# Expert tiles of 240 tokens, second product by row blocks, paced filler products, output stored by banks

## The chip, the cores and the metric

One core of a Trainium2 chip. The metric is the device time of the program in microseconds. The kernel uses TensorE (PE) for products, VectorE (DVE), ScalarE (ACT) and GpSimd (POOL) for the rest, and the queues of SyncE (SP), ScalarE and GpSimd to issue DMAs. Everything is float32; the large products are made of three products of rounded parts (`fp32r`).

## The reference

```python
B, H, S, D = 4, 8, 768, 48          # attention with a decaying state
for t in range(S):
    cur = einsum('bhd,bhe->bhde', u[None] * kt, vt)
    y[:, :, t] = einsum('bhd,bhde->bhe', rt, state + cur)
    state = wt[:, :, :, None] * state + einsum('bhd,bhe->bhde', kt, vt)
x = y.transpose(0, 2, 1, 3).reshape(3072, 384)

do_compute = x @ w_skip > 0         # MoE: 8 experts, top 1, some tokens skip it
logits = xc @ w_gate; e_idx = argmax(logits); gate_w = softmax(logits)[e_idx]
for e in range(8):
    h = maximum(xc[mask] @ w1[e], 0)            # 384 -> 1024
    y[mask] = gate_w[mask, None] * (h @ w2[e])  # 1024 -> 384
x[do_compute] = xc + y

h = x @ w_in                         # 384 -> 2048
return (h * clip(h + 3, 0, 6) / 6) @ w_out      # 2048 -> 384
```

## The kernel before

The program has five stages, one behind the other, each engine with an instruction list of its own and semaphores between them. `ready(eng, sem, n)` waits until item n of a producer is done, and `free(eng, sem, n, depth)` until a buffer of that depth is free for item n. A semaphore named `x_done` counts what its name says: `gy_done` the second products, `delta_done` the scaled results, `hl_done` the low parts of h, `w1l_done` and `w2l_done` the low parts of the weights.

**Attention** works on 24 units (4 batches of 6 blocks of 128 tokens). Each unit's result is stored twice, to `xa_dram` and `xb_dram`, and its logits are kept.

**Routing** plans the expert tiles. A chain of small VectorE operations (`link`, each waiting for the one before by the semaphore `chain`) finds each token's expert, counts tokens (`COUNT` and `RANK` are products on TensorE), rounds each expert's count up to whole tiles of `SL` = 256 slots, and gives each token a slot: a tile number `til_i` and a place `pos_i`. One-hot matrices `pos_oh`, `val_first` and `vals` go through TensorE (`table`, line 1133) and come out as token numbers by slot: `TAB0` for the first two tiles (`idx_first`), `TAB` for all (`idx_tab`). While TensorE has nothing to do it multiplies the identity by itself (`fill(n)`, line 1118; each product is two matmul instructions). GpSimd turns the counts into the number of tiles (`ntiles`) and each tile's expert (`etab`). SP waits for these and for the stored attention output, then loads w1 and w2 of the first expert. GpSimd gathers the rows of the first two tiles by indirect DMA, then their gates.

**Expert tiles** run in a loop over `tiles`. For each, TensorE does the first product (h transposed, 8 blocks of 128 features by 256 tokens, into four PSUM banks `HP`), transposes the next tile's rows (`transpose_g`, line 1154), and does the second product: for each of the 8 feature blocks f, for both row blocks i of 128 tokens, into the banks `GY[i]` (384 columns). Each product is `three_part`: high by high, high by low, low by high (lines 1158 to 1160). ScalarE makes the high parts (`w_hi`, `h_hi`, `xg_hi`) and VectorE the low parts; VectorE also scales by the gates (`delta`, line 817). GpSimd adds the tokens' old values and scatters the rows to `xb_dram`. SP loads w2 of a tile once w2 of the last tile is split, and w1 of the next once w1 is split.

**Handover.** The last tile isn't read back from memory. The first 512 tokens of `xb_dram` are transposed by TensorE into three banks `TP_FIRST`, and the last tile's rows that fall among them are added by products with `in_group` (one-hot by token), d_hi and d_lo, row block by row block.

**Final product** has 6 groups of 512 tokens. For each of 16 blocks f there are 9 matmuls into `FP`, a chain ACT, DVE, ACT, DVE (relu, product, g_hi, g_lo) and 9 matmuls into the three output banks `OP`, two blocks behind. At the end of a group ScalarE (banks 0 and 1) and VectorE (bank 2) scale the output into `o_sb`, and SP stores 768 KB.

## Time and profile before

| what | value |
|---|---|
| median of 3 timed runs | 725.02 us (724.1 to 725.04) |
| profiled execution, own time | 726.03 us |
| profiled execution, span (first to last instruction) | 724.0 us |
| mean granted TensorE clock | 0.992 of 2.4 GHz |
| TensorE matmul, busy | 698.4 us, 96% of the span |
| VectorE, ScalarE, GpSimd, busy | 442.5, 288.9 and 157.4 us |
| first matmul of the expert tiles | 179.27 us |
| first matmul of the final product's first group | 326.97 us |
| last matmul ends | 718.96 us |

Times are microseconds from the first instruction. In the profile a busy TensorE is not TensorE at its peak: matmuls overlap, and one of 256 columns is shown 0.28 us long though the next starts 0.12 us behind it. What counts is the distance between starts. The clock column is 1.00 for 2.4 GHz and 0.50 for 1.2 GHz.

### The profile page before, as it was taken

What the parts mean: (1) busy time and instruction counts of PE and PEld (TensorE: products, weight loads), DVE (VectorE), ACT (ScalarE), POOL (GpSimd) and SP (SyncE); (2) the same over time, 40 slices, a digit from 0 to 9 for tenths busy, and PEclk for the clock granted to TensorE, in tenths of its full rate; (3) what the DMA queues carried; (4) which work ended last, traced back from release to release, by engine and by line L of the source; (5) the groups of instructions that cost most, each with busy time, mean ns of one, the idle gap of its engine ahead of it and who ended that gap; (6) DMA issues with size and microseconds to landing.
All of it is one profiled execution on the core that took longest, in us unless ns stands there. A gap on an engine that the chain in (4) does not pass through costs nothing.

```text
span 724.0 us, 14109 instructions
## 1 busy us (share of the span) xinstructions
PE 698.4 (96%) x5013; PEld 604.0 (83%) x5013; DVE 442.5 (61%) x619; ACT 288.9 (40%) x529; POOL 157.4 (22%) x200
## 2 busy tenths in 40 slices
PE   6989898989999999999999999999999999999997
PEld 5877777779999999987888888888888888888885
DVE  5999999875788888887564334433543443354332
ACT  1324242412655555556444333433333343333332
POOL 8544444312455555530000000000000000000000
PEclk9999999998999999999999999999999999999999
DMA  8988887117566655535341200400040030001001
GB/s 338 338 310 301 293 289 284 67 67 281 180 224 223 221 219 217 214 122 153 102 87 55 33 0 0 87 0 0 0 87 0 0 75 12 0 0 43 1 1 43
DMA packets 56350, 89.93 MB, mean 124 GB/s; under 512 B 35394, under 2 KB 42238, under 8 KB 51076
## 3 DMA queue, kind: packets, MB, share of 16 engines
q1 hardware_dynamic: 46272, 74.03, 30.7%
q10 hardware_dynamic: 7236, 9.67, 3.8%
q0 software_dynamic: 2816, 5.88, 2.3%
q8 instruction: 16, 0.26, 0.1%
q14 instruction: 10, 0.08, 0.0%
HBM read 73.07 MB, written 17.32 MB: 125 GB/s over the span
## 4 chain that ended last, share of the span: by engine, by line
PE 83%; DVE 10%; issue 3%; DMA 1%; ACT 1%; ACTq 0%; POOL 0%; DVEq 0%; SPq 0%; PEldq 0%; POOLq 0%
PE psum L1158 24%; PE psum L1160 24%; PE psum L1159 24%; PE psum L1090 3%; DVE attention L635 3%; DVE attention L654 2%; DVE attention L671 2%; PE psum L1118 2%; DVE attention L662 1%; DMA attention<-wrkv_dram 1%; PE psum L1154 1%; PE psum L1039 1%; PE psum L1133 1%; PE psum L1102 1%; PE psum L1049 1%
## 5 line engine op out<-in xcount | busy, mean ns | idle before, releaser
L849 DVE SCALAR_TENSOR_TENSOR last<-last,psum 128x512 f32<-128x512 f32 x96 | 66.0, 688 | 145.1 <-ACT last L986 145.1
L986 ACT ACTIVATE last<-psum,three 128x512 f32<-128x512 f32 x96 | 66.2, 689 | 151.2 <-PE psum L1160 151.2
L1158 PE MATMUL psum<-xT_hi,wm_hi 128*128 128x512 f32 x288 | 112.1, 389 | 0.6 <-DVE xT_lo L834 0.6
L1160 PE MATMUL psum<-xT_hi,wm_lo 128*128 128x512 f32 x288 | 112.1, 389 | 0.0
L1159 PE MATMUL psum<-xT_lo,wm_hi 128*128 128x512 f32 x288 | 112.0, 389 | 0.0
L1158 PE MATMUL psum<-g_hi,wm_hi 128*128 128x512 f32 x288 | 112.0, 389 | 0.0
L1159 PE MATMUL psum<-g_lo,wm_hi 128*128 128x512 f32 x288 | 112.0, 389 | 0.0
L1160 PE MATMUL psum<-g_hi,wm_lo 128*128 128x512 f32 x288 | 112.0, 389 | 0.0
L853 DVE TENSOR_TENSOR g_lo<-last,g_hi 128x512 fp32r<-128x512 f32 x96 | 66.5, 693 | 67.3 <-ACT g_hi L989 67.3
L989 ACT CAST g_hi<-last 128x512 fp32r<-128x512 f32 x96 | 59.7, 622 | 75.2 <-DVE last L849 75.2
L1158 PEld LDWEIGHTS psum<-xT_hi,wm_hi 128*128 128x128 f32 x288 | 54.1, 188 | 12.2 <-issue 1.0
L1160 PEld LDWEIGHTS psum<-xT_hi,wm_lo 128*128 128x128 f32 x288 | 54.1, 188 | 11.4
L1160 PEld LDWEIGHTS psum<-g_hi,wm_lo 128*128 128x128 f32 x288 | 54.0, 188 | 11.3
L1159 PEld LDWEIGHTS psum<-g_lo,wm_hi 128*128 128x128 f32 x288 | 54.1, 188 | 11.2
L1158 PEld LDWEIGHTS psum<-g_hi,wm_hi 128*128 128x128 f32 x288 | 54.0, 188 | 11.2
L1159 PEld LDWEIGHTS psum<-xT_lo,wm_hi 128*128 128x128 f32 x288 | 54.0, 188 | 11.1
L1158 PE MATMUL psum<-xg_hi,w_hi 128*128 128x256 f32 x192 | 54.6, 284 | 0.0
L1159 PE MATMUL psum<-xg_lo,w_hi 128*128 128x256 f32 x192 | 54.4, 283 | 0.0
L1160 PE MATMUL psum<-xg_hi,w_lo 128*128 128x256 f32 x192 | 54.3, 283 | 0.0
L494 POOL TENSOR_TENSOR attention<-attention 128x256 f32<-128x256 f32 x48 | 36.7, 768 | 35.3 <-PE psum L1049 20.9
L801 DVE TENSOR_TENSOR w_lo<-experts,w_hi 128x768 fp32r<-128x768 f32 x32 | 41.0, 1280 | 4.9 <-ACT w_hi L958 4.7
L1158 PE MATMUL psum<-w_hi,h_hi 128*128 128x384 f32 x128 | 43.4, 339 | 0.0
(154 smaller groups left out, 1181.9 us busy)
## 6 DMA issues: line engine op xcount, KB each, us to landing
experts<-w_in_dram SPq DMA_DIRECT2D x17, 1536.0 KB, 6.6
attention<-wrkv_dram SPq DMA_DIRECT2D x24, 1024.0 KB, 5.4
attention<-wrkv_dram SPq DMA_DIRECT2D x24, 260.0 KB, 3.0
last<-wm_in_dram SPq DMA_DIRECT2D x16, 384.0 KB, 3.3
xa_dram<-attention ACTq DMA_DIRECT2D x24, 192.0 KB, 2.3
xb_dram<-attention ACTq DMA_DIRECT2D x24, 192.0 KB, 2.5
out_dram<-last SPq DMA_DIRECT2D x6, 768.0 KB, 3.7
x_in<-xb_dram SPq DMA_DIRECT2D x60, 64.0 KB, 2.3
```

Of the source, the lines that this page charges most:

```text
L494: ins = nc.gpsimd.tensor_tensor(rk[s][:, 2 * i:2 * i + 2, :], r_raw[s][:, 2 * i:2 * i + 2, :], k_raw[s][:, 2 * i:2 * i + 2, :], ALU.mult)
L635: nc.vector.tensor_tensor_scan(flat(rest[c % 3])[:, ::-1], w_raw[s][:, 1:PAIRS * Q + 1][:, ::-1], flat(last1)[:, ::-1], 0.0, ALU.mult, ALU ...
L654: nc.vector.tensor_tensor_scan(flat(lead[q]), w_raw[s][:, 0:PAIRS * Q], flat(linit[q]), 0.0, ALU.mult, ALU.add).then_inc(lead_done, 1)
L801: nc.vector.tensor_tensor(w2_lo[:, blk, :], w2_raw[:, blk, :], w2_hi[:, blk, :].bitcast(F32), ALU.subtract).then_inc(w2l_done, 1)
L849: nc.vector.scalar_tensor_tensor(out=g6[i], in0=rel[i], scalar=6.0, in1=FP[i], op0=ALU.min, op1=ALU.mult).then_inc(g6_done, 1)
L853: nc.vector.tensor_tensor(g_lo[:, i, :], g6[i], g_hi[:, i, :].bitcast(F32), ALU.subtract).then_inc(glo_done, 1)
L986: nc.scalar.activation(rel[i], FP[i], ACT.Relu, bias=three[:, 0:1]).then_inc(rel_done, 1)
L989: nc.scalar.copy(g_hi[:, i, :], g6[i]).then_inc(ghi_done, 1)
L1090: ins = pe.matmul(YP[outs, x, j * P:(j + 1) * P], v_sb[s][:, h * HP2:(h + 1) * HP2], att[q][:, h, :], start=(c == 0), stop=(j == 1), skip_ ...
L1158: pe.matmul(dst, a_hi, b_hi, start=first, stop=False)
L1159: pe.matmul(dst, a_hi, b_lo, start=False, stop=False)
L1160: return pe.matmul(dst, a_lo, b_hi, start=False, stop=last)
```

## The change

- **Tiles of at most 240 tokens.** `ROOM` = 240. A tile still has 256 slots in memory, but only 240 are filled: an expert's count is rounded up to multiples of 240 (by a float scaling and a conversion to integer, with at least one tile for expert 0, `least`), and a token's slot number s becomes s + 16 x floor(s / 240). The first product runs on 240 columns; the second product keeps its shapes.
- **First weights ahead.** SP loads w1 and w2 of expert 0 as soon as attention has read its buffers. ScalarE casts w1 directly behind its exponential. In the loop SP loads the next tile's w1 and then its w2.
- **Paced fills.** Fills are tied to steps of the VectorE chain (`pace(step, n)`: wait for the step, then n fills) instead of standing in two long runs.
- **Second table in halves.** `til_oh` and `vals` are made in two halves, and TensorE takes each as it comes.
- **Row-block order.** The second product does all of row block 0, then all of row block 1, and `gy_done` counts row blocks. A delta waits for its own block. The first product of a tile starts with two of three parts of the low input.
- **Handover.** All d_hi products come first, then all d_lo; GpSimd's last additions wait until the d_lo are made.
- **Output by banks.** In the last group the last two blocks are ordered (0,14) (1,14) (0,15) (1,15) (2,14) (2,15), pairs of bank and block. Each bank is scaled and stored on its own, 256 KB each.

```diff
-TILES = (N + E * (SL - 1)) // SL
+ROOM = 240
+TILES = (N + E * (ROOM - 1)) // ROOM
...
-FAR = 8192.0
+FAR = 1000.0
+MID = (ROOM - 1) / 2
...
-            def load_w1(t, e):
-                ready(sp, w1l_done, t * KD + (-1))
+            def load_w1(e):
                 sp.dma_start(w1_raw, w1_in[bass.ds(e, 1)].rearrange("o p (k f) -> (o p) k f", k=KD)).then_inc(w1_in_s, 16)
 
-            def load_w2(t, e):
-                ready(sp, w2l_done, t * QH + (-1))
+            def load_w2(e):
...
-            for s in range(RAW):
-                sp.wait_ge(x_out[s], 32 * UNITS // RAW + 32)
-            load_w1(0, expert(0))
-            with sp.Fori(0, tiles) as t:
-                load_w2(t, expert(t))
-                load_w1(t + 1, expert(t + 1))
+            ready(sp, y_done, UNITS - 1)
+            ready(sp, dv_done, UNITS - 1)
+            load_w1(0)
+            load_w2(0)
+            tiles = tiles_used(sp)
+            last = ahead_of_last(sp)
+            with sp.Fori(0, last) as t:
+                e = expert(t + 1)
+                ready(sp, w1l_done, t * KD + (KD - 1))
+                load_w1(e)
+                ready(sp, w2l_done, t * QH + (QH - 1))
+                load_w2(e)
+            ready(sp, w1l_done, last * KD + (KD - 1))
+            load_w1(expert(last + 1))
...
-            store_group(GROUPS - 1)
-            sp.wait_ge(o_out, 16 + 16 * GROUPS)
+            for k in range(KD):
+                sp.wait_ge(end_done[k], 1)
+                sp.dma_start(out[k * P:(k + 1) * P, (GROUPS - 1) * GT:GROUPS * GT], o_sb[:, k, :]).then_inc(o_out, 16)
+            sp.wait_ge(o_out, 16 * GROUPS + 16 * KD)
...
+            pool.wait_ge(dlo_done, SB)
             sums(last)
...
+            link(nc.vector.tensor_scalar(far, far, -MID / ROOM, None, ALU.add))
             dve.wait_ge(ex_done, 1)
             link(nc.vector.reduce_sum(gate, ex, X))
             dve.wait_ge(count_done, 1)
-            link(nc.vector.tensor_scalar(up_i, COUNT, float(SL - 1), None, ALU.add))
-            link(nc.vector.tensor_scalar(room_i, up_i, 8, 8, ALU.arith_shift_right, ALU.logical_shift_left))
-            link(nc.vector.tensor_copy(room, room_i))
+            link(nc.vector.tensor_scalar(up_i, COUNT, 1.0 / ROOM, MID / ROOM, ALU.mult, ALU.add))
+            link(nc.vector.scalar_tensor_tensor(out=room, in0=up_i, scalar=float(ROOM), in1=least[:],
+                                                op0=ALU.mult, op1=ALU.max))
...
-            link(nc.vector.tensor_tensor(slot_i, slot, far, ALU.add))
+            link(nc.vector.scalar_tensor_tensor(out=at_i, in0=slot, scalar=1.0 / ROOM, in1=far, op0=ALU.mult, op1=ALU.add))
+            link(nc.vector.scalar_tensor_tensor(out=slot_i, in0=at_i, scalar=float(SL - ROOM), in1=slot,
+                                                op0=ALU.mult, op1=ALU.add))
...
+            half = UNITS // 2
+            for i in (0, half):
+                u = slice(i, i + half)
+                link(nc.vector.tensor_tensor(til_oh[:, u], down(til_i[:, u], half, COLS), along(iota_p[:, 0:COLS], half, COLS),
+                                             ALU.is_equal))
+                nc.vector.tensor_tensor(vals[:, u], til_oh[:, u], down(tokv[:, u], half, COLS), ALU.mult).then_inc(vals_done, 1)
...
-                ready(dve, gy_done, t)
                 ready(dve, keep_done, t)
                 ready(dve, yg_done, t * SB + (-1))
                 for i in range(SB):
+                    ready(dve, gy_done, t * SB + i)
...
+                dve.wait_ge(o_out, g * 16 + 16)
+                if not ahead:
+                    dve.wait_ge(part_done, 4)
+                    nc.vector.tensor_scalar(o_sb[:, 1, :], OP[1], 1.0 / 6.0, None, ALU.mult).then_inc(end_done[1], 1)
+                    return
+                split_x(g + 1)
...
+            def w1_part(t):
+                act.wait_ge(w1_in_s, t * 16 + 16)
+                for k in range(KD):
+                    nc.scalar.copy(w1_hi[:, k, :], w1_raw[:, k, :]).then_inc(w1h_done, 1)
+
+            w1_part(0)
...
+                if not ahead:
+                    act.wait_ge(part_done, 3)
+                    nc.scalar.activation(o_sb[:, 0, :], OP[0], ACT.Copy, scale=1.0 / 6.0).then_inc(end_done[0], 1)
+                    act.wait_ge(part_done, 6)
+                    nc.scalar.activation(o_sb[:, 2, :], OP[2], ACT.Copy, scale=1.0 / 6.0).then_inc(end_done[2], 1)
+                    return
+                split_x(g + 1, TP, lambda k: ready(act, xt_done, g * KD + k))
...
-            fill(8)
+            def pace(step, n):
+
+                pe.wait_ge(chain, step)
+                fill(n)
+
+            fill(3)
+            pace(3, 1)
+            pace(4, 1)
+            pe.wait_ge(dif_done, 1)
+            fill(1)
+            for step in (5, 6, 7, 8):
+                pace(step, 1)
+            fill(1)
             pe.wait_ge(oneh_done, 1)
...
-            fill(19)
-
-            def table(dst, v, between):
...
+            for step in range(13, 16):
+                pace(step, 1)
+            pe.wait_ge(ecmp_done, 1)
+            fill(1)
+            for step in range(16, 23):
+                pace(step, 2 if step == 17 else 1)
             pe.wait_ge(first_done, 1)
-            table(TAB0, val_first, 1).then_inc(tab0_done, 1)
+            fill(3)
...
+            fill(1)
+            pe.wait_ge(tables0, 1)
+            fill(5)
+            for i in range(UNITS):
+                if i % (UNITS // 2) == 0:
+                    pe.wait_ge(vals_done, i // (UNITS // 2) + 1)
+                ins = piece(TAB, vals, i)
+            ins.then_inc(tab_done, 1)
+            for k in range(2):
+                ready(pe, w1l_done, k)
+                fill(3)
...
-                ready(pe, xgl_done, t * 2 + 1)
+                ready(pe, xgl_done, t * 2)
                 for f in range(K1):
                     if f % HB == 0:
                         free(pe, hl_done, t * QH + f // HB, QH)
                     for k in range(KD):
+                        if f == 0 and k == 2:
+                            ready(pe, xgl_done, t * 2 + 1)
                         c = slice(f * P, (f + 1) * P)
-                        ins = three_part(HP[f // HB][:, (f % HB) * SL:(f % HB + 1) * SL], w1_hi[:, k, c], w1_lo[:, k, c],
-                                         xg_hi[:, k, :], xg_lo[:, k, :], k == 0, k == KD - 1)
+                        ins = three_part(HP[f // HB][:, (f % HB) * SL:(f % HB) * SL + ROOM], w1_hi[:, k, c], w1_lo[:, k, c],
+                                         xg_hi[:, k, 0:ROOM], xg_lo[:, k, 0:ROOM], k == 0, k == KD - 1)
...
-                free(pe, delta_done, t * SB + (SB - 1), SB)
-                for f in range(K1):
-                    if f % HB == 0:
-                        ready(pe, w2l_done, t * QH + f // HB)
-                        ready(pe, hl_done, t * QH + f // HB)
-                    for i in range(SB):
-                        c = slice(i * P, (i + 1) * P)
+                for i in range(SB):
+                    free(pe, delta_done, t * SB + i, SB)
+                    c = slice(i * P, (i + 1) * P)
+                    for f in range(K1):
+                        if i == 0 and f % HB == 0:
+                            ready(pe, w2l_done, t * QH + f // HB)
+                            ready(pe, hl_done, t * QH + f // HB)
                         ins = three_part(GY[i], h_hi[:, f, c], h_lo[:, f, c], w2_hi[:, f, :], w2_lo[:, f, :],
                                          f == 0, f == K1 - 1)
-                ins.then_inc(gy_done, 1)
-
+                    ins.then_inc(gy_done, 1)
...
+                if ahead:
+                    out_block(g, K2 - 2)
+                    out_block(g, K2 - 1)
+                else:
+                    for k, f in ((0, K2 - 2), (1, K2 - 2), (0, K2 - 1), (1, K2 - 1), (2, K2 - 2), (2, K2 - 1)):
+                        out_part(g, f, k).then_inc(part_done, 1)
...
+            for part, split_done in ((d_hi, dhi_done), (d_lo, dlo_done)):
+                for i in range(SB):
+                    pe.wait_ge(split_done, i + 1)
+                    final = part is d_lo and i == SB - 1
+                    for k in range(KD):
+                        ins = pe.matmul(TP_FIRST[k], part[:, i, k * P:(k + 1) * P], in_group[:, i, :], start=False,
+                                        stop=final, skip_group_check=True)
+                        if final:
+                            ins.then_inc(tp_done, 1)
```

## Rows read from the trace of the kernel before

**Rows 1.** The page's first line.

```profile
span 724.0 us, 14109 instructions
```

**Rows 2.** Busy time by stage; columns named in the first line, x counts instructions.

```profile
core 0: us, PE busy (x) PEld busy (x) DVE busy (x) ACT busy (x) POOL busy (x), PEclk, DMA share, GB/s
...
153.00:179.20 26.20, 23.48 (x163) 23.10 (x163) 18.58 (x42) 4.98 (x9) 6.07 (x11) 0.81 0.51 190
179.20:320.40 141.20, 141.20 (x1010) 141.20 (x1010) 113.07 (x134) 79.17 (x113) 74.24 (x90) 1.00 0.57 206
...
326.90:719.00 392.10, 391.99 (x1728) 324.20 (x1728) 168.21 (x245) 149.19 (x234) 0.00 (x0) 1.00 0.14 33
```

**Rows 3.** Timeline of routing: start, us, engine, line, operation, [idle before, releaser].

```profile
162.47 3.56 DVE L766 TENSOR_TENSOR pos_oh<-routing,iota_p 128x768 fp32r<-128x768 int32 x4
163.18 0.34 SPq L401 DMA_DIRECT2D experts<-w_in_dram  x1
...
168.15 0.16 DVE L771 TENSOR_SCALAR idx_first<-psum 128x4 uint32<-128x4 f32 x1 [1.68 <-PE psum L1133]
...
169.26 1.29 POOL L556 DMA_INDIRECT experts<-xa_dram,idx_first  x1 [7.69 <-DVE idx_first L771]
...
169.76 2.94 ACT L943 CAST w_hi<-experts 128x1024 fp32r<-128x1024 f32 x3 [1.29 <-DMA experts<-w_in_dram]
170.85 3.47 PE L1133 MATMUL psum<-vals,pos_oh 128*128 128x42 f32 x24 [0.89 <-DVE vals L774]
...
171.84 3.50 DVE L790 TENSOR_TENSOR w_lo<-experts,w_hi 128x1024 fp32r<-128x1024 f32 x3 [1.04 <-ACT w_hi L943]
...
179.27 0.56 PE L1158 MATMUL psum<-xg_hi,w_hi 128*128 128x256 f32 x1
```

**Rows 4.** Products by width: the page's group, then timeline and durations (min/median/max).

```profile
L1158 PE MATMUL psum<-xg_hi,w_hi 128*128 128x256 f32 x192 | 54.6, 284 | 0.0
...
180.04 0.28 PE L1159 MATMUL psum<-xg_lo,w_hi 128*128 128x256 f32 x1
180.16 0.28 PE L1160 MATMUL psum<-xg_hi,w_lo 128*128 128x256 f32 x1
...
164.55 0.81 PE L1133 MATMUL psum<-val_first,pos_oh 128*128 128x4 f32 x6
...
158.44 0.49 PE L1124 MATMUL psum<-routing,before 128*128 128x192 f32 x2
...
L1133 PE MATMUL psum<-vals,pos_oh x24: 267/267/383, 170.8 to 173.9; 128*128 128x42 f32 x24
```

**Rows 5.** Timeline of the last tile and the handover.

```profile
309.55 0.94 DVE L801 TENSOR_TENSOR w_lo<-experts,w_hi 128x768 fp32r<-128x768 f32 x1
...
312.05 0.42 PE L1158 MATMUL psum<-w_hi,h_hi 128*128 128x384 f32 x1
...
312.30 0.69 DVE L804 SCALAR_TENSOR_TENSOR h_lo<-psum,h_hi 128x512 fp32r<-128x512 f32 x1 [0.34 <-ACT h_hi L960]
...
322.15 2.30 DVE L823 TENSOR_TENSOR d_lo<-delta,d_hi 128x384 fp32r<-128x384 f32 x2
...
323.36 0.50 PE L1232 MATMUL psum<-in_group,d_hi 128*128 128x512 f32 x1 [1.43 <-DVE d_lo L823]
...
325.09 0.39 PE L1233 MATMUL psum<-in_group,d_lo 128*128 128x512 f32 x1
```

**Rows 6.** DMA issues (median us to landing) of two windows, and TensorE's clock.

```profile
experts<-w_in_dram SPq DMA_DIRECT2D x3, 1536.0 KB, 6.6
...
experts<-xa_dram,idx_first POOLq DMA_INDIRECT x2, 3.1
...
172.90:179.20 6.30, 6.30 (x32) 0.50 0.54 180
```

**Rows 7.** The tail's evacuation, its store, and the page's 192 KB store.

```profile
719.00 1.08 ACT L995 ACTIVATE last<-psum 128x512 f32<-128x512 f32 x2 [4.05 <-PE psum L1160]
...
out_dram<-last SPq DMA_DIRECT2D x1, 768.0 KB, 3.5
...
xa_dram<-attention ACTq DMA_DIRECT2D x24, 192.0 KB, 2.3
```

More of the change, by code:

```diff
@@ L46 @@
 SCANNED = CLEARED + 1
-FILLED = SCANNED + 3 + 2 + 1 + 4
+FILLED = SCANNED + 4 + 2 + 1 + 1 + 4
 CONSTS = FILLED + 3
@@ L184, in build @@
         up_i = rt.take(E).bitcast(I32)
-        room_i = rt.take(E).bitcast(I32)
         room = rt.take(E)
@@ L189, in build @@
         slot = rt.take(UNITS)
+        at_i = rt.take(UNITS).bitcast(I32)
         slot_i = rt.take(UNITS).bitcast(I32)
@@ L339, in build @@
         yf_done = sem("yf_done")
+        part_done = sem("part_done")
+        end_done = [sem(f"end_done{k}") for k in range(KD)]
         oa_done = sem("oa_done")
@@ L436, in store_group @@
                 sp.dma_start(out[:, bass.ds(g * GT, GT)].rearrange("(a p) n -> p a n", p=P), o_sb).then_inc(o_out, 16)
-            sp.wait_ge(sc_out, ahead_of_last(sp) * (16 * SB) + 16)
+            sp.wait_ge(sc_out, last * (16 * SB) + 16)
             sp.sem_inc(sp_turns, 1)
@@ L474, in _ @@
             nc.gpsimd.memset(last1[:, :, P:Q], 1.0).then_inc(consts, 1)
-            for t in (ident[:], before[:], zrow[:]):
+            nc.gpsimd.memset(least[:, 0:1], float(ROOM)).then_inc(consts, 1)
+            for t in (ident[:], before[:], zrow[:], least[:, 1:E]):
                 nc.gpsimd.memset(t, 0.0).then_inc(consts, 1)
@@ L796, in _ @@
             x_part(0)
+            tiles = tiles_used(dve)
             with dve.Fori(0, tiles) as t:
@@ L938, in x_part @@
                     nc.scalar.copy(xg_hi[:, k0:k1, :].rearrange("p k t -> p (k t)"), GX[i]).then_inc(xgh_done, 1)
-            def w1_part(t):
-                act.wait_ge(w1_in_s, t * 16 + 16)
-                for k in range(KD):
-                    nc.scalar.copy(w1_hi[:, k, :], w1_raw[:, k, :]).then_inc(w1h_done, 1)
             def keep(t):
                 nc.scalar.copy(x_keep[:, bass.ds((t % 2) * SB, SB), :], xg).then_inc(keep_done, 1)
-            w1_part(0)
             x_part(0)
+            tiles = tiles_used(act)
             for i in range(SB):
@@ L1124, in _, with piece @@
             pe.matmul(RANK, before[:], oneh.rearrange("p e i -> p (e i)"), start=False, stop=True).then_inc(rank_done, 1)
-            fill(19)
-            def table(dst, v, between):
-                for i in range(UNITS):
-                    if i % CH == 0:
-                        if i:
-                            fill(between)
-                        pe.wait_ge(pos_done, i // CH + 1)
-                    ins = pe.matmul(dst, pos_oh[:, i, :], v[:, i, :], start=(i == 0), stop=(i == UNITS - 1))
-                return ins
-            pe.wait_ge(first_done, 1)
-            table(TAB0, val_first, 1).then_inc(tab0_done, 1)
+            for step in range(13, 16):
[4 more added lines that the diff above has]
+                pace(step, 2 if step == 17 else 1)
+            pe.wait_ge(first_done, 1)
+            fill(3)
+            def piece(dst, v, i):
+                return pe.matmul(dst, pos_oh[:, i, :], v[:, i, :], start=(i == 0), stop=(i == UNITS - 1))
+            for i in range(UNITS):
+                if i % CH == 0:
+                    if i:
+                        fill(1)
+                    pe.wait_ge(pos_done, i // CH + 1)
+                ins = piece(TAB0, val_first, i)
+            ins.then_inc(tab0_done, 1)
             pe.wait_ge(gate_done, 1)
             pe.transpose(GATE, gate, ident[:]).then_inc(gateT_done, 1)
-            fill(8)
-            pe.wait_ge(vals_done, 1)
-            table(TAB, vals, 0).then_inc(tab_done, 1)
-            fill(3)
+            fill(1)
+            pe.wait_ge(tables0, 1)
+            fill(5)
+            for i in range(UNITS):
+                if i % (UNITS // 2) == 0:
[5 more added lines that the diff above has]
+                fill(3)
             tiles = tiles_used(pe)
@@ L1162, in _ @@
             transpose_g(0)
-            fill(6)
+            fill(5)
             pe.wait_ge(gate_sb_done, 1)
@@ L1227, in _ @@
             pe.sem_inc(pe_turns, 1)
-            for i in range(SB):
-                pe.wait_ge(dlo_done, i + 1)
-                for k in range(KD):
-                    c = slice(k * P, (k + 1) * P)
-                    pe.matmul(TP_FIRST[k], d_hi[:, i, c], in_group[:, i, :], start=False, stop=False, skip_group_check=True)
-                    ins = pe.matmul(TP_FIRST[k], d_lo[:, i, c], in_group[:, i, :], start=False, stop=(i == SB - 1),
-                                    skip_group_check=True)
-                    if i == SB - 1:
-                        ins.then_inc(tp_done, 1)
+            for part, split_done in ((d_hi, dhi_done), (d_lo, dlo_done)):
[7 more added lines that the diff above has]
+                            ins.then_inc(tp_done, 1)
             with pe.Fori(0, GROUPS - 1) as g:
```

33 lines of the change are left out of this document (11 added, 22 removed).

## The prediction

> **What bounds the kernel now.** I read the span first [rows 1], then a table of busy time by stage [rows 2]. The stages are 153 us of attention, 26.2 us of routing, 141.2 us of expert tiles, 6.5 us of handover, 392 us of final product, and 5 us of tail. In the expert tiles and in the final product TensorE is busy for the whole stretch (141.20 of 141.20; 391.99 of 392.10). There only fewer or cheaper matmuls help, and a faster helper engine gives nothing. In routing, handover and tail TensorE is waiting or doing filler products, and the end is set by chains through the other engines. So I cost four places separately: routing, the tiles, the handover, the tail. Attention and the body of the final product keep their instructions, so they keep their time.
>
> The span is 724.0 us, the profiled execution 726.03 us, the median of the three timed runs 725.02 us. I sum savings on the profiled one and take the same savings off the median, which is 1.0 lower.
>
> **Tile count.** The price of the tiles hangs on their number. The reference's inputs with its default seed give 194, 234, 156, 201, 198, 219, 156 and 156 tokens to the eight experts (counted by evaluating the reference in numpy). The largest is 234, under 240, so both kernels make 8 tiles; the 192 first-product matmuls of one kind [rows 4] are 8 x 24, so before makes 8.
>
> **The tiles.** In the first product each tile has 8 x 3 x 3 = 72 matmuls with 256 moving columns. Two neighbours start 0.12 us apart [rows 4]. That makes 8.64 of the 141.2 / 8 = 17.65 us of a tile; the second product and six transposes are the rest. In the final product 1728 matmuls of 512 columns fill 391.99 us [rows 2], 0.2268 us each. From 256 to 512 columns that is 0.1068 us, one column a cycle at 2.4 GHz, so 16 columns less are 0.0067 us and the interval becomes 0.1133. That gives 576 x 0.0067 = **3.84 us**.
> Bounds: matmuls of only 4 columns with 128 weight columns start (0.81 - 0.25) / 5 = 0.112 us apart [rows 4]. That is the floor which a weight load sets here; it lies just below 0.1133. If the cost at 240 fell to it, the gain is 4.8 us; if the interval at 256 is itself already set by something other than columns, it is 0. I take 3.84, because 240 lies next to 256, which with 512 gives one column a cycle.
> The Trainium skill ("TensorE: Matmul & The Clock Gate", section "Back-to-back issue gap") gives N/2.4 + 2.5 ns, an estimate of 109.2 ns at 256 columns and 102.5 at 240; its section "LDWEIGHTS (loading the stationary operand)" gives P/1.2, 106.7 ns for 128 weight columns. By the two together the weight load would bind at 240, and the estimate of the gain would be 2.5 ns x 576 = 1.4 us and the time 716.3. The trace disagrees with the first figure (120 measured at 256), which is why the sum goes by rows.
>
> Row-block order of the second product: matmuls, widths and count stay. It needs all four banks of h and all of w2 in its first half. The last h_lo of the last tile ends at 312.30 + 0.69 = 312.99 and the product starts at 312.05 [rows 5]. Under the old order its bank is used after 36 matmuls, under the new after 18, at 312.05 + 3.12 = 315.17. So 2.2 us are left and nothing stalls; shorter first products take 0.5 us of that at most. If the cover were gone each tile would pay the overshoot once. Next late would be the first-weight split of the following tile: VectorE's work of a tile fills 113.07 / 8 = 14.1 of 17.65 us [rows 2] and would still fit 17.17. SP's order in the loop is the same as before (w1, then w2, each after the split that frees its buffer), and GpSimd's queue keeps its order. The deltas are now released one by one. The first finds VectorE still in in_group, an operation ahead in its queue, and runs right behind it, in time that it now idles before the deltas. The reordered waits of ScalarE (the second product's end asked at the top of the loop) name the same event. Cost: 0.
>
> **Routing.** Now: the position table gives idx_first at 168.15. The gathers are issued from 169.26 on, behind both weight loads, the first of them issued at 163.18 [rows 3]. The casts and splits of w1 run 169.76 to 175.34 [rows 3]. The second table runs on TensorE from 170.85, at a clock that falls from 1.00 to 0.50 (2.4 to 1.2 GHz) at 172.9, after 0.85 us of idle; then come fill, six transposes, and fill, in one queue, each instruction at 0.213 us instead of 0.11. The first tile starts at 179.27, two matmuls of it still at 1.2 GHz [rows 3, 6].
> What the change does, step by step:
> - w1 and w2 of expert 0 are issued when the last y is done, about 152.4. At 6.6 us a load [rows 6] w1 is in by about 159, when ScalarE has nothing to do; its three casts (2.94 us) are over by 162. The loads run beside the last writes of xa and xb, for which nobody waits before 168.
> - The chain on VectorE: one operation more on far, one more for slot_i, one less for room, each about 0.2 us (idx_first, as small, is busy 0.16 [rows 3]). Net 0.2 us; pos_oh then ends at 166.03 + 0.2 = 166.25.
> - The first table: before, 19 fills held TensorE until 164.5 and the table ended about 168.0, 2 us behind pos_oh. Now 3 fills stand ahead of it, and its last six products (0.67 us) follow pos_oh: done at about 167.1, idx_first 167.25 to 167.4, 0.9 earlier.
> - The second table's inputs in two halves: 4 operations of about 0.65 us (now two of 1.21) from 167.4: done at 170.0. The table's second half on TensorE then needs 12 x 0.112: 171.4.
> - The w1 split starts at 170.0 and, at 3.50 us, ends 173.5 (175.34 before); idx_tab 173.75.
> - TensorE: 3 fills, a wait for the second split (172.4), 3 fills: 173.05. The gathers are issued 0.95 us behind idx_first (169.26 behind 168.31), at 168.4 and 170.0; with nothing else on the queues they take 3.1 us [rows 6]: landed 171.5 and 173.1. Transposes to 173.9, xg_hi to 174.5, xg_lo to 175.2. First tile at **175.3**.
> The gates go early too: their keep is needed only for the first w2 split behind. So 4.0 us, and 0.2 for the first matmuls, of which two still run at half the clock now: **4.2 us**. The paced fills cost nothing by themselves: each is shorter than the steps it follows, and where it overshoots, the tables wait for VectorE anyway. What they buy is the clock. Bound below: everything from the second table on at 1.2 GHz as now; then the 12 products, 6 fills and 6 transposes take twice as long, the start is about 178, and the gain 1.3. Bound above: transposes wait for nothing but the split; the gain is 5.
>
> **Handover.** Now: 12 transposes of x_in end at about 321.9, then 1.43 us of waiting, under it two deltas, d_hi, and two d_lo of 1.15 us while GpSimd adds; 12 matmuls from 323.36 [rows 5]. After: the first delta and its d_hi lie under the product. The second delta ends 321.45, its d_hi 322.0. The d_lo pair runs without GpSimd's adds beside it. A 768-column w_lo takes 0.94 us when alone [rows 5], so 384 are about 0.55: done 322.1 and 322.7. TensorE goes straight from the transposes into six d_hi products (321.8 to 323.16) and six d_lo (to 324.5). The first of three banks is finished by the tenth of the twelve, started at 321.8 + 9 x 0.227 = 323.84. Now it is the eighth, started at 325.09 [rows 5]. What follows it (xT_hi, xT_lo, first matmul) is unchanged, so **1.25 us**. Bounds: 0.7 if d_lo stays at 1.19 each, 1.6 at most. GpSimd's adds and last scatters start 0.7 later, but the add is faster and the blocks of wm that wait for them are used many microseconds on.
>
> **Tail.** Now ScalarE evacuates two banks from 719.00 to 720.08, then one store of 768 KB takes 3.5 us [rows 7]. After, banks 0 and 1 are done three and two products of three matmuls (2.04 and 1.36 us) ahead of the end, and stored under it. Left is one activation (0.60) and a store of 256 KB. The nearest store, 192 KB, takes 2.3 us in the busier attention stage [rows 7]; I take 2.2. So 0.48 + 1.3 = **1.8 us**, bounds 1.2 and 2.0. The new order wants the last block of g 0.68 us sooner. Its chain (activation, product, cast, split, 0.69 + 0.69 + 0.62 + 0.69 with hand-overs, 2.9 us) has 2.04 + 1.36 = 3.4 us of products over it, so nothing waits.
> At the start GpSimd has two memsets more (0.2 us); TensorE's warm-up behind them ends ahead of the first keys and hides it.
>
> **Sum.** 4.2 + 3.84 + 1.25 + 1.8 = 11.1 us. 726.0 becomes 714.9, the median 725.0 becomes **713.9**.
>
> **Rivals.**
> - *TensorE stays at 1.2 GHz in routing, or the gathers land late* (15%): routing gives 1.3 instead of 4.2, 716.8. For it: the clock fell twice here, the second time in the middle of products [rows 6]. Against: an idle stretch lies a little before each fall (0.89 us before the second table [rows 3]), and pacing fills those up.
> - *A weight load takes over just under 256 columns, so 240 cost as much* (8%): 717.7, or between that and the forecast where it takes over half way. For it: the floor of 0.112 lies only 0.008 under 0.120. The rule of the Trainium skill's section on LDWEIGHTS, above, is this rival at its half-way point.
> - *The new order stalls the second product*, half a microsecond a tile (4%): 717.9. Against: the 2.2 us.
> - *Slower: under 256 columns an fp32r product no longer runs one column a cycle* (6%). The fp32 products of 192 columns here start 0.163 us apart, 2 cycles a column [rows 4]; at that price 240 columns are about 0.203 us, the tiles grow by 576 x 0.083 = 47.8 us instead of shrinking by 3.84, and the time is 765. It decides from an interval of 0.1328 on (the other 7.3 us, divided by 576, above 0.120). For it: the trace has no fp32r product between 42 and 256 columns, and those of 4 and 42 sit on the floor of the weight load. Against: from 4 to 42 columns the duration grows from 251 to 267 ns, 38 cycles for 38 columns.
> - *A ninth tile* (2%), if the inputs timed aren't those counted: 17.1 us more, 731.
> The forecast itself has 65%, with its own range 712 to 716.
>
> **Numbers.** A measurement tells about 0.2% (1.5 us) from no change. All cases but the last two are faster: faster 0.91, same 0.01, slower 0.08. The range from 711.3 to 717.9 holds the forecast, the cold clock, the unchanged interval and the stall, and leaves out the two slow cases and the outer ends.
>
> **What would show it.** First-product matmuls 0.113 us apart and their first start near 175.3; the clock row at 1.00 through routing; d_lo near 0.55 us; no idle of TensorE in the tiles; a last store under 2.4 us. The forecast is wrong if the 240-column interval is above 0.12, or if TensorE waits within a tile.

## The result and the profile after

The kernel after takes 720.35 us (median of 6 runs, 718.06 to 721.38), the kernel before 725.03 us on the same chip (6 runs, 724.07 to 726.37). The ratio is 0.9928, interval [0.9913, 0.9943]. It is faster, but by 4.7 us and not by 11.1, and 720.35 lies above the range that ended at 717.9.

The profiled execution is the shortest of the six, 718.06 us. So its trace can't show what makes the others longer, and that was half of the question. First the page's first line, its group for the first product, and the table of busy time by stage (columns as in [rows 2]), all of the kernel after.

```profile
span 716.0 us, 14067 instructions
...
L1210 PE MATMUL psum<-xg_hi,w_hi 128*128 128x240 f32 x192 | 52.8, 275 | 0.4 <-DVE xg_lo L799 0.4
...
166.60:176.90 10.30, 10.30 (x49) 10.24 (x49) 6.41 (x9) 0.17 (x1) 5.39 (x4) 0.50 0.44 129
179.07:315.80 136.73, 136.73 (x1009) 136.69 (x1010) 119.07 (x136) 79.95 (x114) 79.32 (x90) 1.00 0.58 208
321.00:712.60 391.60, 391.60 (x1728) 324.12 (x1728) 168.82 (x245) 149.69 (x234) 2.44 (x2) 1.00 0.14 34
```

The timeline gives the stages in each trace. The columns are us. Attention, the loop over the tiles and the final product each end here where their last product starts; routing and the handover are what lies between, and the tail is what follows.

```
kernel        attention  routing   loop    handover  final   tail   span
before         153.98     25.29   141.01     6.69   391.60   5.42   723.99
after          153.11     25.96   136.45     5.46   391.58   3.44   716.00
difference      -0.87     +0.67    -4.56    -1.23    -0.02  -1.98    -7.99
```

The tiles, the handover and the tail pay. Routing, whose instructions the change rearranged most, costs more. The 0.87 us of attention can't be put down to an edit: the profiled run of before was 1.0 above its median (726.03 against 725.02), and the kernel with the tiles alone, whose attention is that of before, ends it at 152.98 in its trace.

Routing, in the timeline of after (start, us, engine, line, operation, idle before and releaser):

```profile
151.50 0.34 SPq L403 DMA_DIRECT2D experts<-w_in_dram  x1
...
159.13 2.94 ACT L954 CAST w_hi<-experts 128x1024 fp32r<-128x1024 f32 x3 [3.77 <-DMA experts<-w_in_dram]
...
166.44 0.16 DVE L787 TENSOR_SCALAR idx_first<-psum 128x4 uint32<-128x4 f32 x1 [0.64 <-PE psum L1174]
...
168.81 5.29 PE L1174 MATMUL psum<-vals,pos_oh 128*128 128x44 f32 x24
173.94 2.91 PE L1145 MATMUL psum<-ident 128*128 128x128 f32 x12
176.63 0.96 PE L1206 MATMUL psum<-ident,experts 128*128 128x128 f32 x6
...
179.07 0.37 PE L1210 MATMUL psum<-xg_hi,w_hi 128*128 128x240 f32 x1 [0.36 <-DVE xg_lo L799]
```

The early load, the early casts and the early idx_first are there: 166.44 against 168.15 [rows 3], of which 0.87 comes from attention. But from 166.6 to 176.9 the granted clock is 0.50, the lower level of 1.2 GHz, for 10.3 us where before had 3.4 and 6.8 in two pieces. The 24 products of the second table take 5.29 us, 0.213 apart, against 3.47 [rows 3], and six fills (twelve instructions) and six transposes stand behind them in the same queue. The first tile starts at 179.07 instead of 179.27.

Tiles, handover and tail of after, from the timeline:

```profile
196.23 0.27 PE L1210 MATMUL psum<-xg_hi,w_hi 128*128 128x240 f32 x1
...
204.29 0.82 PE L1206 MATMUL psum<-ident,experts 128*128 128x128 f32 x6
...
316.58 1.22 DVE L841 TENSOR_TENSOR d_lo<-delta,d_hi 128x384 fp32r<-128x384 f32 x2
...
316.92 1.64 PE L1293 MATMUL psum<-in_group,d_hi 128*128 128x512 f32 x6
318.40 1.54 PE L1293 MATMUL psum<-in_group,d_lo 128*128 128x512 f32 x6
...
711.63 2.31 SPq L475 DMA_DIRECT2D out_dram<-last  x3
...
out_dram<-last SPq DMA_DIRECT2D x3, 256.0 KB, 2.0
```

The 72 first products of the second tile run from 196.23 to 204.29: 8.06 / 72 = 0.1119 us each, against 0.120 [rows 4]. The two d_lo together take 1.22 us against 2.30, and the twelve products follow the transposes without the wait of 1.43 [rows 5]. The stores of 256 KB land in 2.0 us (median of three), the one of 768 KB in 3.5 [rows 7].

### The profile page after: what moved, and what is told of

It is laid out like the page before. It is cut to its first block, busy times and chain, and to the rows that moved or that the text cites. A ratio compares the mean times of both kernels' runs of the same rounds, so it can differ in the third digit from the quotient of the medians.

```text
span 716.0 us, 14067 instructions
## 1 busy us (share of the span) xinstructions
PE 693.3 (97%) x5011; PEld 597.8 (83%) x5011; DVE 446.7 (62%) x622; ACT 289.2 (40%) x529; POOL 168.6 (24%) x202
## 4 chain that ended last, share of the span: by engine, by line
PE 83%; DVE 10%; issue 4%; POOL 1%; ACT 1%; ACTq 0%; DVEq 0%; POOLq 0%
PE psum L1210 24%; PE psum L1212 24%; PE psum L1211 24%; PE psum L1117 3%; DVE attention L648 3%; DVE attention L667 2%; DVE attention L684 2%; DVE attention L675 1%; PE psum L1174 1%; PE psum L1066 1%; PE psum L1145 1%; PE psum L1206 1%; PE psum L1129 1%; PE psum L1076 1%; PE psum L1047 1%
## 5 line engine op out<-in xcount | busy, mean ns | idle before, releaser
L1211 PEld LDWEIGHTS psum<-xT_lo,wm_hi 128*128 128x128 f32 x288 | 54.1, 188 | 11.1
L1210 PE MATMUL psum<-xg_hi,w_hi 128*128 128x240 f32 x192 | 52.8, 275 | 0.4 <-DVE xg_lo L799 0.4
L1212 PE MATMUL psum<-xg_hi,w_lo 128*128 128x240 f32 x192 | 52.7, 275 | 0.0
L1211 PE MATMUL psum<-xg_lo,w_hi 128*128 128x240 f32 x192 | 52.7, 274 | 0.0
L819 DVE TENSOR_TENSOR w_lo<-experts,w_hi 128x768 fp32r<-128x768 f32 x32 | 46.9, 1466 | 3.5 <-ACT w_hi L981 3.2
L506 POOL TENSOR_TENSOR attention<-attention 128x256 f32<-128x256 f32 x48 | 39.9, 836 | 31.8 <-PE psum L1076 19.4
```

What stands on the lines that cost most here:

```text
L506: ins = nc.gpsimd.tensor_tensor(rk[s][:, 2 * i:2 * i + 2, :], r_raw[s][:, 2 * i:2 * i + 2, :], k_raw[s][:, 2 * i:2 * i + 2, :], ALU.mult)
L819: nc.vector.tensor_tensor(w2_lo[:, blk, :], w2_raw[:, blk, :], w2_hi[:, blk, :].bitcast(F32), ALU.subtract).then_inc(w2l_done, 1)
L1210: pe.matmul(dst, a_hi, b_hi, start=first, stop=False)
L1211: pe.matmul(dst, a_hi, b_lo, start=False, stop=False)
L1212: return pe.matmul(dst, a_lo, b_hi, start=False, stop=last)
```

## The experiments

### First set: which parts pay, and is the result repeated

**after once more.** No edit.

> The changed kernel once more, for a second trace and more times. Its profile showed TensorE at 1.2 GHz for 10.2 us of routing and the first tile at 179.1 instead of the forecast 175.3. Theory A (the clock of routing is what was missed): executions with a higher mean clock are the shorter ones, 715 to 718 us, and the median stays near 720. Theory B (something outside routing, that differs between executions): the time does not go with the clock, and the trace shows another stage longer than in the first trace.

Measured: 720.1 us (717.94 to 721.41), ratio 0.9931 [0.9917, 0.9944]; the trace repeats the first one (span 715.91, 10.2 us at 1.2 GHz). The single runs show an order that I had not expected. With mean granted clocks of 0.990 and 0.993 they took 717.9 to 719.3 us, with 0.998 they took 720.9, 721.3 and 721.4. The executions in which TensorE is slowed less are longer. A cold clock can't be all that is missing.

**The tiles alone.** The kernel before, with the 240-token tiles and what belongs to them in the plan:

```
+ROOM = 240
+TILES = (N + E * (ROOM - 1)) // ROOM
-  HP[f // HB][:, (f % HB) * SL:(f % HB + 1) * SL]
+  HP[f // HB][:, (f % HB) * SL:(f % HB) * SL + ROOM]
```

> The kernel before with the 240-token tiles alone. In the changed kernel's trace the 240-column matmuls start 0.112 us apart instead of 0.120. If that holds here: 576 x 0.0083 = 4.8 us off, a ratio of 0.9934, 720.3 us. If the interval were 0.1133 as forecast, 3.84 us. If the time that the tiles save is lost in routing (one chain operation more, another clock phase): under 3 us.

Measured: 723.63 us, 0.9982 [0.9963, 1.0002], in two clusters: six runs from 720.8 to 721.9 and six from 725.4 to 727.4, five microseconds apart. The profiled one is of the lower: loop 137.50 instead of 141.01 us. The clock doesn't tell the clusters apart: it is 0.991 to 0.995 in both. So the cheaper tiles can be had, and in half of the executions something takes all of it back. In the profiled one a scatter (GpSimd's indirect store of a tile's rows) takes from issue to landing, in the median:

```profile
xb_dram<-experts,to_col POOLq DMA_INDIRECT x15, 2.8
```

**After with tiles of 256.** `ROOM = 256`.

> The changed kernel with ROOM = 256, so tiles as wide as before and everything else changed. Theory C: a tile lasts 17.6 us; 4.8 us are given back where nothing waits, and less than 1 us where GpSimd's loop is what binds: 720.5 to 723 us, median 722, with a smaller spread than the changed kernel. Rival D (the row-block order makes the waits): the same spread and waits, 724 us.

Measured: 722.15 us, 0.9958 [0.9944, 0.9972]. Its trace has the same routing as that of after (26.00 and 25.96) and a loop of 140.81 against 136.45: 4.36 us for the width alone.

**After with the fills of before** (8, 19, 8, 3 and 6 in place of the paced ones):

```
-            fill(3)
-            pace(3, 1)
...
+            fill(8)
```

> The changed kernel with the filler products of the kernel before (8, 19, 8, 3 and 6 in runs, no pacing). Theory A (pacing lets the clock fall, since paced TensorE does less in routing): this is faster than the changed kernel, by up to 3 us, 717 us. Rival (the fill makes no difference, both fall to 1.2 GHz somewhere in routing): 720 us. If pacing does help: slower, 722 to 723 us.

Measured: 721.89 us, 0.9948 [0.9935, 0.9961]. The trace says more than the time: routing is 2.85 us *shorter* than in after (23.11), with 3.4 us less at 1.2 GHz, and the kernel is longer all the same, as the loop takes 142.11 us and the handover 6.57.

**After with expert 0's weights loaded and cast where before has it:**

```
+            for s in range(RAW):
+                sp.wait_ge(x_out[s], 32 * UNITS // RAW + 32)
+            sp.wait_ge(plan, 3)
             load_w1(0)
```

> The changed kernel with expert 0's weights loaded where the kernel before loads them, and cast behind the gates. Theory A: the first tile waits for w1's low part at about 175.3 plus what the paced fills add, so routing is 0 to 2 us longer, 720 to 722 us. Rival (the early load disturbs the last stores of attention and so the chain): 1 us faster or more, 719 us.

Measured: 721.29 us, 0.9936 [0.9924, 0.9949]; routing 23.14, loop 141.52, handover 6.54. Here the first tile starts at 176.1, three microseconds earlier than in after, and the span is 3.2 us longer. This trace shows what the shortest execution of after hides. The waits of TensorE from routing to handover (line waited for: us in total, times, longest), the scatters' landing time in the loop, and the timeline of the first scatter and of one full tile:

```profile
PE psum L1209 <- DMA experts<-xa_dram,from_col: 3.2, 6, 0.9
...
PE psum L1287 <- DMA x_in<-xb_dram: 0.9, 1, 0.9
...
xb_dram<-experts,to_col POOLq DMA_INDIRECT x14, 6.7
...
202.13 1.12 POOL L610 DMA_INDIRECT xb_dram<-experts,to_col  x1 [0.30 <-issue]
202.41 0.33 SPq L406 DMA_DIRECT2D experts<-w_in_dram  x1
...
256.39 1.55 POOL L610 DMA_INDIRECT xb_dram<-experts,to_col  x1 [0.17 <-POOL experts L604]
257.08 0.33 SPq L406 DMA_DIRECT2D experts<-w_in_dram  x1
258.25 0.99 POOL L610 DMA_INDIRECT xb_dram<-experts,to_col  x1 [0.30 <-issue]
265.06 0.31 POOL L567 COPY to_col<-idx_tab 128x1 uint32 x2 [5.83 <-DMA xb_dram<-experts,to_col]
267.60 1.00 POOL L571 DMA_INDIRECT experts<-xa_dram,from_col  x1 [0.86 <-POOL from_col L567]
...
274.42 1.55 POOL L610 DMA_INDIRECT xb_dram<-experts,to_col  x1 [0.17 <-POOL experts L604]
```

The same in after:

```profile
PE psum L1210 <- DVE xT_lo L852: 1.0, 1, 1.0
...
xb_dram<-experts,to_col POOLq DMA_INDIRECT x14, 2.9
...
204.33 1.11 POOL L607 DMA_INDIRECT xb_dram<-experts,to_col  x1 [0.30 <-issue]
206.08 0.33 SPq L406 DMA_DIRECT2D experts<-w_in_dram  x1
...
253.63 1.55 POOL L607 DMA_INDIRECT xb_dram<-experts,to_col  x1 [0.16 <-POOL experts L601]
255.48 1.13 POOL L607 DMA_INDIRECT xb_dram<-experts,to_col  x1 [0.30 <-issue]
257.25 0.33 SPq L406 DMA_DIRECT2D experts<-w_in_dram  x1
258.33 0.31 POOL L564 COPY to_col<-idx_tab 128x1 uint32 x2 [1.72 <-DMA xb_dram<-experts,to_col]
263.66 1.00 POOL L568 DMA_INDIRECT experts<-xa_dram,from_col  x1 [0.86 <-POOL from_col L564]
270.72 1.55 POOL L607 DMA_INDIRECT xb_dram<-experts,to_col  x1 [0.17 <-POOL experts L601]
```

GpSimd scatters a tile's rows, waits until they have landed, prepares the next positions, gathers rows and gates, adds, and scatters again. In after the load of the next w2 goes out 0.64 us behind the last scatter (255.48 + 1.13, 257.25) and the scatters have landed 1.72 us behind their issue. In the other kernel the load of 1536 KB goes out 0.28 us behind the start of the second scatter's issue in the first meeting (202.13, 202.41) and between the two scatters later on, and GpSimd waits 5.83 us. Its cycle is then 274.42 - 256.39 = 18.03 us, where TensorE's tile is 270.72 - 253.63 = 17.09 us. Without its wait GpSimd would need 18.03 - 5.83 = 12.2. So GpSimd sets the pace, uses up its lead in the first tiles, and TensorE then waits for gathered rows six times. The new theory: *a first tile that starts early moves the w2 load ahead of the scatters or into their issue, and the loop and the handover give back what routing won.* A rival: the longer loop comes from the early start in another way, say from gathers beside loads, whatever the order.

### Second set: the order of load and scatter

**Scatter first.** After, with the w2 load held until both scatters of the tile before have landed (`sc_out` starts at 16 from the store of a zero row, and each scatter adds 16):

```
                 ready(sp, w2l_done, t * QH + (QH - 1))
+                sp.wait_ge(sc_out, t * (16 * SB) + 16)
                 load_w2(e)
```

> The changed kernel, with one wait more on SP: the next tile's w2 is loaded only when the last tile's scatters have landed. Theory C (in some executions the w2 load is issued ahead of the scatters, its packets hold the scatters back by 4 us, GpSimd's loop of places, gathers, gates, sums and scatters grows past the 17.07 us of a tile, and TensorE waits for gathered rows): no execution has TensorE waiting in a tile, the loop takes 136.5 us always, executions at the high clock become the shortest, 714 to 716 us, and the median is 715 to 717.5. Rival D (the gathers are late for another reason, such as an early start of the tiles alone): median 720, as the changed kernel. Rival E (the w2 load is then late itself and the casts wait): TensorE waits for w2's low parts, 721 us or more.

Measured: 716.95 us (715.3 to 720.0), 0.9891 [0.9871, 0.9912]. The order of clock and time has turned round: with a clock of 0.988 720.0, at 0.993 718.0 and 718.2, at 0.995 and 0.998 715.3 to 715.9. Its page's first line, the scatters, the first load behind a scatter, and the waits of TensorE:

```profile
span 713.9 us, 14081 instructions
...
xb_dram<-experts,to_col POOLq DMA_INDIRECT x15, 2.6
...
202.55 1.12 POOL L609 DMA_INDIRECT xb_dram<-experts,to_col  x1 [0.30 <-issue]
205.40 0.33 SPq L406 DMA_DIRECT2D experts<-w_in_dram  x1
...
PE psum L1212 <- DVE xT_lo L854: 1.0, 1, 1.0
PE psum L1208 <- DMA experts<-xa_dram,idx_first: 0.8, 1, 0.8
PE psum L1212 <- DVE xg_lo L801: 0.4, 1, 0.4
```

The first tile starts as early as in the two kernels above (routing 22.48 us), the loop takes 137.61 and the handover 5.46, and no product waits for a gather of the loop. The loop's 1.16 us over that of after lie in its first tile: 18.31 us against 17.16, with a wait of 0.8 for the second tile's rows, which are gathered ahead of the loop. So the rival holds for about a microsecond of the early start, and the order for the rest.

**Weights first.** The opposite: after, with the scatter held until the next w2 split is done.

```
                 sums(t)
+                ready(pool, w2l_done, t * QH + (2 * QH - 1))
                 scatter(t)
```

> The changed kernel, with GpSimd's scatters held until the next tile's w2 is split, so that the w2 load is issued at the same time or ahead. Theory C: every execution shows the late scatters, GpSimd's loop above 17.07 us and TensorE waiting for rows; loop 141 us or more, all times 720 us or more, median 721 to 725. Rival D: median 720 with the same spread as the changed kernel.

Measured: 725.02 us (722.74 to 729.64), 1.0015 [0.9996, 1.0034]: the whole gain of the change is gone. In its trace:

```profile
PE psum L1208 <- DMA experts<-xa_dram,from_col: 3.0, 5, 0.9
...
PE psum L1286 <- DMA x_in<-xb_dram: 2.4, 1, 2.4
...
xb_dram<-experts,to_col POOLq DMA_INDIRECT x14, 5.6
```

The wait itself costs GpSimd 1.84 us in most tiles, so this run is not the order alone; 141.15 of loop and 8.07 of handover come from both.

**The same in the kernel with the tiles alone.** The two clusters should fall together if they are the same collision. The tiles-alone kernel, with the load of each tile's w2 held for the scatters of the tile two before it, which is the order of scatter first:

```
                 ready(sp, w2l_done, t * QH + (-1))
+                sp.wait_ge(sc_out, past)
```

> The kernel before with 240-token tiles, and SP's load of w2 held until the scatters of two tiles back have landed. 240-token tiles alone fell into two clusters, 720.8 to 721.9 and 725.4 to 727.4. Theory C: the second cluster is gone, all times 720 to 722.5, median 721, ratio 0.994. Rival D (the clusters come from elsewhere): both remain, median near 723.6.

Measured: 720.91 us (720.26 to 722.57, 5 runs), 0.9942 [0.9929, 0.9956]. None of the five lies in the upper cluster. The profiled one is the longest: its first tile takes 20.95 us, with waits of 1.8 us for the first gathers and 3.4 us at 1.2 GHz, and every later tile 17.07.

**More fills against the cold clock.** Scatter first, with two fills instead of one at the steps 16 and 18 to 22:

```
-                pace(step, 2 if step == 17 else 1)
+                pace(step, 2)
```

> The first kernel of this call with two fills instead of one at six of the paced steps. If the clock falls because the paced stretch before the first table does too little, more executions keep 2.4 GHz and the median is 0.5 to 2 us under a_scfirst. If it falls wherever it falls: the same. If the fills now hold up the first table: 0.5 us more.

Measured: 716.29 us, 0.9892 [0.9874, 0.9911], no different from scatter first. The trace of routing still has 3.4 us at 1.2 GHz, at 171.5 instead of 166.4: more fills didn't remove the cold stretch. That they moved it isn't shown, as the kernel with the old order below has the fills of scatter first and its stretch at 171.1.

### Third set: parts of the change, with the collision out of the way

Scatter first with the **second product in the old order** (both blocks inside the loop over f), with the **old fills**, and with the **late weights of expert 0**; the edits are those above, and for the order

```
+                for f in range(K1):
...
+                    for i in range(SB):
+                        c = slice(i * P, (i + 1) * P)
```

> a_scfirst with the old order of the second product (feature block outside, row block inside). If the order is worth only what the handover takes from it (a delta done ahead): 0.5 to 0.7 us longer, 717.5, and TensorE never waits in a tile. If it also takes pressure from GpSimd's loop: 2 us or more.

> a_scfirst with the old runs of fills. The old 19 fills end about 0.9 us after the first table could begin, so this is 0.5 to 1.5 us longer than a_scfirst at the same clock, 717.5 to 718.5. If pacing costs clock: as long or shorter, 716 to 717.

> a_scfirst with expert 0's weights loaded and cast where the kernel before did it. In the trace of the changed kernel with late weights the first tile began at 176.1, and at 175.8 with early ones and the wait, so the early load looks worth next to nothing: the same within 1 us, 717. If w1's low part had been what the first tile waits for: 2 us longer, 719.

```
scatter first                716.95   0.9891 [0.9871, 0.9912]
  with the old order         715.75   0.9879 [0.9861, 0.9898]
  with the old fills         716.38   0.9886 [0.9867, 0.9905]
  with late weights          716.95   0.9891 [0.9874, 0.9908]
```

The three intervals overlap that of scatter first for the most part. Each of the three parts is worth nothing that these runs can tell. For the old order that is a miss, as 717.5 was expected from the handover; its handover took 5.46 us, the same as in scatter first. The old order with scatter first is the shortest kernel of the study, 715.75 us.

## Why the prediction missed

**The tiles: the interval held, the neighbours didn't.** The prediction's 0.1133 us was measured as 0.1119, on the floor of 0.112 that it had named as its bound, and the gain of that term is 576 x (0.120 - 0.1119) = 4.7 us instead of 3.84 (4.56 in the loop of the shortest executions). (The prediction wrote 4.8 us for that bound; 576 x 0.008 is 4.6.) The rival of a takeover under 256 columns would have made 240 columns dearer than forecast, and they are cheaper: they start as close as 4 columns do. That the weight load sets this floor is the prediction's reading; no run here varies the weights. The Trainium skill ("TensorE: Matmul & The Clock Gate", section "LDWEIGHTS (loading the stationary operand)") gives P/1.2 ns for a weight load, an estimate of 106.7 ns for 128 weight columns; the distance between starts measured 111.9. The other formula that the prediction took from the Trainium skill, N/2.4 + 2.5 ns (same page, section "Back-to-back issue gap"), stands there for an isolated matmul, so the 120 ns measured between products with weight loads don't speak against it. The row-block order costs nothing, as forecast: in scatter first the tiles behind the first take 17.07 us with either order.

**The step that failed** is the sentence on the queues of the loop: "SP's order in the loop is the same as before ..., and GpSimd's queue keeps its order ... Cost: 0". Each queue does keep its own order. What changes is the order *between* them: the w2 load is released by VectorE's split and the scatters come at the end of GpSimd's chain of gathers and sums. When the first tile starts three microseconds earlier (the late weights against after), the first load of the loop behind a scatter moves by 3.7 us (206.08 to 202.41) and the scatter by 2.2 (204.33 to 202.13), so the load meets it, and the scatters of the loop then take 6.7 instead of 2.9 us to land. The prediction costed the loop with "no idle of TensorE in the tiles" and never asked how much GpSimd's cycle had to spare: it is 12.2 us and the wait for a landing, so it fits into a tile of 17.1 up to a wait of 4.9 (1.72 in after, 5.83 with the late weights). The lower cluster of the tiles-alone kernel landed its scatters in 2.8 us and the upper one went away with the held load. No trace shows the upper cluster; from this it is concluded, not shown, that the tiles, with the few steps of routing that belong to them, bring the collision in half of the executions. The price is 141.52 - 136.45 = 5.1 us in the loop and 6.54 - 5.46 = 1.1 in the handover, where the late last scatter holds up x_in.

**Routing: 4.2 forecast; measured -0.7 where the clock is cold for long, 1.7 to 2.8 in the traces of the other variants.** The rival of the cold clock (priced at 1.3 instead of 4.2, chance 15%) is what both traces of after show, and worse than its price: the whole 10.2 us and not only the part from the second table on, at 1.2 GHz. "What they buy is the clock" is borne out by no run: the old fills had 3.4 us less at 1.2 GHz in their trace and a routing 2.85 us shorter. With the clock up for most of the second table the first tile starts at 175.83 in scatter first against 175.3 forecast, from an attention that had ended 0.63 us earlier, so 2.8 of the 4.2 us are there at best. The early weights, the first step of that chain, aren't what brings them: with late weights the first tile starts at 176.10, with late weights and scatter first at 176.43.

```profile
166.40:169.80 3.40, 3.40 (x19) 3.40 (x18) 2.97 (x6) 0.25 (x1) 1.67 (x2) 0.50 0.03 8
...
169.10 3.17 PE L1176 MATMUL psum<-vals,pos_oh 128*128 128x44 f32 x24
172.11 1.58 PE L1147 MATMUL psum<-ident 128*128 128x128 f32 x12
...
173.53 0.82 PE L1208 MATMUL psum<-ident,experts 128*128 128x128 f32 x6
...
175.83 0.37 PE L1212 MATMUL psum<-xg_hi,w_hi 128*128 128x240 f32 x1 [0.36 <-DVE xg_lo L801]
```

In scatter first (its windows and timeline) the clock is low for 3.4 us only, and that ends during the second table: the 24 products take 3.17 us instead of 5.29, and the first tile is 3.2 us earlier than in after.

**Handover and tail** held: 1.23 against 1.25 and 1.98 against 1.8. Both are read from traces (the old fills and the late weights lose the former again through the late x_in); neither was undone by a run of its own. The tiles alone leave them as they were, 6.70 and 5.42 us. The earlier first delta is no part of the 1.23, as the old order has the same handover; the faster d_lo and the order of the twelve products are what is left.

**How the two faults add.** In the executions of after with mean clocks of 0.990 and 0.993, routing gives -0.7, the tiles start late, no collision: 717.9 to 719.4. In those with 0.995 and 0.998 routing should give about 2, and the loop and handover take 6 back: 720.9 to 721.4. The latter have no profile, and a mean clock doesn't say in which stage the low stretches lie; that they are this collision is concluded from the two traces with an early start and from scatter first, where the executions at 0.998 became the shortest. That an early start can take the place of a cold clock and cost more is why neither the old fills nor the late weights alone made the kernel shorter: 721.89 and 721.29. With the collision out of the way and the clock low for 3.4 us only the sum of the stages of its trace is 2.81 + 3.40 + 1.23 + 1.97 = 9.4 us, and the timed gain 725.07 - 716.95 = 8.1.

**What stays open.** What decides in an execution how long the clock stays at 1.2 GHz in routing. The same kernel has mean clocks from 0.990 to 0.998, and with the same code of routing one trace has 10.2 us at 1.2 GHz and another 3.4. No run tried a routing without any idle of TensorE.

## What to carry to other kernels

When a stage is made shorter or starts earlier, list every pair of transfers that different queues issue in it and see which of them goes first now; an order that no wait enforces is an accident of timing, and it should be enforced where a landing is waited for. Give each engine's own cycle, with its waits for landings, beside the period of the bound engine: the engine with 60% busy can be the next bound. And look at the single times and their clocks before the profile: here the profiled execution was the one without the problem.

## What the runs showed of the hardware

- The pair of indirect scatters of GpSimd landed in 5.6 to 6.7 us (medians) where a load of 1536 KB was issued ahead of them or between them, and in 2.6 to 2.9 us where the load came behind both. The distance is small: a load 1.8 us behind the start of the second scatter's issue did no harm (255.48, 257.25), one 0.28 us behind it was the first to collide (202.13, 202.41).
- fp32r matmuls of 240 columns with 128 weight columns start 0.1119 us apart at 2.4 GHz, as close as those of 4 columns [rows 4], and 0.120 us apart at 256. The straight line through 256 and 512 columns gives 0.1133 at 240; why it is less, no run shows.
- The same program ran routing with different times at 1.2 GHz (mean clocks of 0.990 to 0.998 in its runs), and the traces had 3.4, 6.8 or 10.2 us of it; at that clock the table's products of 44 columns were 0.213 us apart.
- d_lo of 384 columns takes 0.61 us (1.22 for two) without GpSimd's adds beside it and 1.15 with them [rows 5]. The Trainium skill ("SBUF — State Buffer", section "🔬 SBUF: two separate sides") has VectorE and GpSimd share a pair of ports that only one of them holds at a time. By that rule such a pair takes longer beside the adds, and the trace agrees.
